# Half-row input matmuls of two chunks paired on the two halves of the TensorE array, with the work ordered in pairs of chunks

## The edit

Before, the term with `win_rest_lo` is one matmul of 128 rows per chunk. Now it takes only the 64 rows of `in_rest` hi: the product of the two lo parts of the rest is left out. The even chunk's weights lie in rows 0 to 63 of `win_rest_lo`, the odd chunk's in rows 64 to 127, and the rest's hi part lies twice, in `in_rest` rows 0 to 63 and in a new tile `in_low` rows 64 to 127. `rest_pairs` issues two matmuls of 64 rows by 128 columns, one on each half of the array's rows, into two PSUM banks, ahead of the other four input matmuls of each of the two chunks. So 20 matmuls of 128 rows per pair of chunks become 18 of 128 rows and 2 of 64 rows. The order on TensorE is now by pairs: the inputs of a pair, then the outputs of the pair two before it. `act` goes from 2 to 4 buffers, `g_hi` and `g_lo` from 4 to 8; ScalarE writes `in_low` in one more instruction per tile and block, and GpSimd makes `win_rest_lo` in two instructions of 64 rows each. The other hunks renumber waits and buffers to fit.

```diff
-LAG = 3
-RING = LAG + 1
-ACT_RING = 2
+GROUP = 2
+AHEAD = 2
+RING = GROUP * AHEAD
+G_RING = 2 * RING
...
-        win_rest_lo = [sb(f"win_rest_lo{m}", [P, F], F32R) for m in (A, B)]
+        win_rest_lo = [sb(f"win_rest_lo{m}", [P, CHUNKS // 2, P], F32R) for m in (A, B)]
...
         def _(pe):
-            def up(m, c, n, tile, first=False, last=False):
+            def rest_pairs(m, k, n, tile, first=False, last=False):
+
+                i, before = source(m, tile, last)
+                if first and k * GROUP % QC == 0:
+                    pe.wait_ge(w_lo_ready, 5 * (k * GROUP // QC) + 3)
+                if k == 0:
+                    pe.wait_ge(in_hi_ready[i], 3 * before + 3)
+                    pe.wait_ge(in_lo_ready[i], 2 * before + 2)
+                if k >= AHEAD or not first_phase(n, k * GROUP):
+                    pe.wait_ge(act_ready, n - RING + GROUP)
+                h = k % AHEAD * GROUP
+                nc.tensor.matmul(h_ps[h][:, :], win_rest_lo[m][0:REST, k, :], in_rest[i][0:REST, :],
+                                 start=True, stop=False)
+                nc.tensor.matmul(h_ps[h + 1][:, :], win_rest_lo[m][REST:P, k, :], in_low[i][REST:P, :],
+                                 start=True, stop=False)
+
+            def up(m, c, tile, last=False):
 
                 f = slice(c * P, (c + 1) * P)
                 h = h_ps[c % RING][:, :]
-                i, before = source(m, tile, last)
-                if first and c % QC == 0:
-                    pe.wait_ge(w_lo_ready, 4 * (c // QC) + 2)
-                if c == 0:
-                    pe.wait_ge(in_hi_ready[i], 2 * before + 2)
-                    pe.wait_ge(in_lo_ready[i], 2 * before + 2)
-                if c >= RING or not first_phase(n, c):
-                    pe.wait_ge(act_ready, n - RING + 1)
-                nc.tensor.matmul(h, win_lo[m][:, f], in_hi[i][:, :], start=True, stop=False)
+                i, _ = source(m, tile, last)
+                nc.tensor.matmul(h, win_lo[m][:, f], in_hi[i][:, :], start=False, stop=False)
                 nc.tensor.matmul(h, win_hi[m][:, f], in_hi[i][:, :], start=False, stop=False)
                 nc.tensor.matmul(h, win_hi[m][:, f], in_lo[i][:, :], start=False, stop=False)
-                nc.tensor.matmul(h, win_rest_lo[m][:, f], in_rest[i][:, :], start=False, stop=False)
                 nc.tensor.matmul(h, win_rest_hi[m][:, f], in_rest[i][:, :], start=False,
                                  stop=True).then_inc(h_ready, 1)
 
+            def ups(m, k, n, tile, first=False, last=False):
+
+                rest_pairs(m, k, n, tile, first, last)
+                for c in range(k * GROUP, (k + 1) * GROUP):
+                    up(m, c, tile, last)
+
...
             def phase(m, n0, tile, then=None, first=False, last=False):
 
 
-                for c in range(CHUNKS):
-                    ahead = c + LAG
-                    if ahead < CHUNKS:
-                        up(m, ahead, n0 + ahead, tile, first, last)
+                for k in range(GROUPS):
+                    ahead = n0 + (k + AHEAD) * GROUP
+                    if k + AHEAD < GROUPS:
+                        ups(m, k + AHEAD, ahead, tile, first, last)
                     elif then:
-                        then(ahead - CHUNKS, n0 + ahead)
-                    down(m, c, n0 + c, tile, first, last)
+                        then(k + AHEAD - GROUPS, ahead)
+                    for c in range(k * GROUP, (k + 1) * GROUP):
+                        down(m, c, n0 + c, tile, first, last)
 
 
             pe.wait_ge(w_hi_ready, 1)
             for _ in range(WARM_UP):
                 nc.tensor.matmul(y_ps[A][:, :], win_hi[A][:, 0:P], win_hi[A][:, 0:QC * P], start=True, stop=True)
-            for c in range(LAG):
-                up(A, c, c, 0, first=True)
-            phase(A, 0, 0, lambda c, n: up(A, c, n, 1), first=True)
-            phase(A, CHUNKS, 1, lambda c, n: (pe.wait_ge(w_lo_ready, 8 * QUARTERS),
-                                              up(B, c, n, 0)))
+            for k in range(AHEAD):
+                ups(A, k, k * GROUP, 0, first=True)
+            phase(A, 0, 0, lambda k, n: ups(A, k, n, 1), first=True)
+            phase(A, CHUNKS, 1, lambda k, n: (pe.wait_ge(w_lo_ready, 10 * QUARTERS), ups(B, k, n, 0)))
             with pe.Fori(0, tiles - 2) as t:
                 n0 = 2 * CHUNKS * t + 2 * CHUNKS
-                phase(B, n0, t, lambda c, n: up(A, c, n, t + 2))
-                phase(A, n0 + CHUNKS, t + 2, lambda c, n: up(B, c, n, t + 1))
+                phase(B, n0, t, lambda k, n: ups(A, k, n, t + 2))
+                phase(A, n0 + CHUNKS, t + 2, lambda k, n: ups(B, k, n, t + 1))
             n0 = 2 * CHUNKS * (tiles - 1)
-            phase(B, n0, tiles - 2, lambda c, n: up(B, c, n, tiles - 1, last=True))
+            phase(B, n0, tiles - 2, lambda k, n: ups(B, k, n, tiles - 1, last=True))
             phase(B, n0 + CHUNKS, tiles - 1, last=True)
...
                 nc.scalar.activation(in_rest[i][0:REST, :], rest[:, :], ACT.Copy).then_inc(in_hi_ready[i], 1)
+                nc.scalar.activation(in_low[i][REST:P, :], rest[:, :], ACT.Copy).then_inc(in_hi_ready[i], 1)
...
                 nc.gpsimd.tensor_tensor(win_lo[m][:, cols], stage_in[s][:, :], win_hi[m][:, cols].bitcast(F32),
                                         ALU.subtract).then_inc(w_lo_ready, 1)
                 gp.wait_ge(w_hi_ready, 3 * q + 2)
-                nc.gpsimd.tensor_tensor(win_rest_lo[m][:, cols], stage_rest[s][:, :],
-                                        win_rest_hi[m][:, cols].bitcast(F32), ALU.subtract).then_inc(w_lo_ready, 1)
+                pairs = slice(qm * QC // 2, (qm + 1) * QC // 2)
+                rest = stage_rest[s][:, :].rearrange("r (c two p) -> r c two p", two=2, p=P)
+                rest_hi = win_rest_hi[m][:, cols].bitcast(F32).rearrange("r (c two p) -> r c two p", two=2, p=P)
+                for odd, rows in enumerate((slice(0, REST), slice(REST, P))):
+                    gp.wait_ge(w_lo_ready, 5 * q + 1 + odd)
+                    nc.gpsimd.tensor_tensor(win_rest_lo[m][rows, pairs, :], rest[rows, :, odd, :],
+                                            rest_hi[rows, :, odd, :], ALU.subtract).then_inc(w_lo_ready, 1)
                 gp.wait_ge(w_hi_ready, 3 * q + 3)
+                gp.wait_ge(w_lo_ready, 5 * q + 3)
```

More of the change, by code:

```diff
@@ L47, in build @@
     QC = CHUNKS // QUARTERS
-    assert width == TAPS - 1 + TILE and 2 * REST == P and CHUNKS % RING == 0 and tiles >= 4
+    GROUPS = CHUNKS // GROUP
+    assert width == TAPS - 1 + TILE and 2 * REST == P and CHUNKS % G_RING == 0 and tiles >= 4 and QC % GROUP == 0
     with ExitStack() as ctx:
@@ L91, in build @@
         in_rest = [sb(f"in_rest{i}", [P, TILE], F32R) for i in range(2)]
-        act = sb("act", [P, ACT_RING, TILE])
+        in_low = [sb(f"in_low{i}", [P, TILE], F32R) for i in range(2)]
+        act = sb("act", [P, RING, TILE])
         g = sb("g", [P, RING, TILE])
-        g_hi = sb("g_hi", [P, RING, TILE], F32R)
-        g_lo = sb("g_lo", [P, RING, TILE], F32R)
+        g_hi = sb("g_hi", [P, G_RING, TILE], F32R)
+        g_lo = sb("g_lo", [P, G_RING, TILE], F32R)
         y = [sb(f"y{m}", [P, TILE]) for m in (A, B)]
@@ L170, in load_quarter @@
                 if q >= 2:
-                    sp.wait_ge(w_lo_ready, 4 * (q - 1))
+                    sp.wait_ge(w_lo_ready, 5 * (q - 1))
                 sp.dma_start(stage_in[s][:, :], w_in[m][0:P, cols]).then_inc(stage_loaded[s], 16)
@@ L222, in up @@
                 nc.tensor.matmul(h, win_rest_hi[m][:, f], in_rest[i][:, :], start=False,
                                  stop=True).then_inc(h_ready, 1)
+            def ups(m, k, n, tile, first=False, last=False):
+                rest_pairs(m, k, n, tile, first, last)
+                for c in range(k * GROUP, (k + 1) * GROUP):
+                    up(m, c, tile, last)
             def down(m, c, n, tile, first=False, last=False):
                 w_hi, w_rest, w_lo = (wout[m][:, c, k * P:(k + 1) * P] for k in range(3))
-                hi, lo = g_hi[:, c % RING, :], g_lo[:, c % RING, :]
+                hi, lo = g_hi[:, c % G_RING, :], g_lo[:, c % G_RING, :]
@@ L231, in down @@
                 if first and c % QC == 0:
-                    pe.wait_ge(w_lo_ready, 4 * (c // QC) + 4)
+                    pe.wait_ge(w_lo_ready, 5 * (c // QC) + 5)
                 if c == 0 and emptied(m, tile, last):
@@ L287, in activate @@
                 sc.wait_ge(h_ready, n + 1)
-                if c >= ACT_RING or not first_phase(n, c):
-                    sc.wait_ge(g_ready, n - ACT_RING + 1)
-                nc.scalar.activation(act[:, c % ACT_RING, :], h_ps[c % RING][:, :],
+                if c >= RING or not first_phase(n, c):
+                    sc.wait_ge(g_ready, n - RING + 1)
+                nc.scalar.activation(act[:, c % RING, :], h_ps[c % RING][:, :],
                                      ACT.Relu if m == A else ACT.Copy).then_inc(act_ready, 1)
@@ L295, in round_hi @@
```

(14 more changed lines are left out.)

## What the kernel has to compute

```python
# _attn_ref: softmax over 7 taps per head, then a causal weighted sum of 7 neighbouring tokens
out = np.einsum('hk,bskhg->bshg', w, x_unf)
...
def _moe_ref(x, w_in, w_out):
    h = x @ w_in                 # 192 -> 2048
    r = np.maximum(h, 0.0)
    return (r * r) @ w_out       # 2048 -> 192
...
def _moe2_ref(x, w_in, w_out):
    h = x @ w_in
    return np.maximum(0.01 * h, h) @ w_out
...
x = attn_out.reshape(B * S, D)   # 16384 x 192
x = _moe_ref(x=x, **moe_kwargs)
return _moe2_ref(x=x, **moe2_kwargs)
```

## The kernel as it stood

| | |
|---|---|
| time, median of 3 | 2363.09 us (2362.44 to 2365.78) |
| span of the profiled execution | 2360.8 us |
| TensorE matmul (PE) busy | 2334.7 us, 99%, 10260 matmuls |
| TensorE weight load (PEld) busy | 1928.3 us, 82% |
| VectorE (DVE) busy | 1741.3 us, 74% |
| ScalarE (ACT) busy | 1297.4 us, 55% |
| GpSimd (POOL) busy | 59.7 us, 3%, all in the first 120 us |
| chain that ended last | PE 96%, DVE 1%, issue 1% |
| VectorE, one `g_lo` / one `g` of block A / of block B | 690 / 709 / 690 ns |
| ScalarE, one `act` / one `g_hi` / one `in_rest` of 64 rows | 598 / 623 / 618 ns |
| GpSimd, one `win_rest_lo`, 128x512, eight in all | 1454 ns |
| longest sum of waits on PE | 10.1 us before the first matmul; `y_rest_ps` L239 for `g_lo`, 9.7 us |

### Its profile

One profiled execution on the slowest core, in us unless ns is written; L12 is line 12 of the kernel. 1 busy time (PEld: TensorE's weight loads), 2 busy tenths in 40 slices (PEclk: granted clock), 3 DMA queues, 4 the chain that ended last, 5 costly groups with the idle time before them and its releaser, 6 DMA issues.

```text
span 2360.8 us, 33130 instructions
## 1 busy us (share of the span) xinstructions
PE 2334.7 (99%) x10260; PEld 1928.3 (82%) x10260; DVE 1741.3 (74%) x2697; ACT 1297.4 (55%) x2331; POOL 59.7 (3%) x36
## 2 busy tenths in 40 slices
PE   6999999999999999999999999999999999999999
PEld 4788888888888888888888888888888888888887
DVE  8777777677777777777777767777777777777765
ACT  5555555555555555555555555555555555555554
POOL 7200000000000000000000000000000000000000
PEclk9999999999999999999999999999999999999999
DMA  3100000000000000000000000000000000000000
GB/s 107 39 14 13 0 13 13 13 13 10 4 13 13 13 13 0 13 13 13 13 0 13 13 13 13 13 0 13 13 13 13 0 13 13 13 13 4 10 7 14
DMA packets 21152, 32.86 MB, mean 14 GB/s; under 512 B 2705, under 2 KB 6801, under 8 KB 21137
## 3 DMA queue, kind: packets, MB, share of 16 engines
q1 hardware_dynamic: 20992, 32.66, 4.7%
q10 hardware_dynamic: 144, 0.01, 0.0%
HBM read 20.08 MB, written 12.58 MB: 14 GB/s over the span
## 4 chain that ended last, share of the span: by engine, by line
PE 96%; DVE 1%; issue 1%; ACT 0%; DMA 0%; POOL 0%; SPq 0%; ACTq 0%
PE y_rest_ps L239 10%; PE y_ps L241 10%; PE y_ps L240 10%; PE y_ps L236 10%; PE y_rest_ps L237 10%; PE h_ps L222 10%; PE h_ps L221 10%; PE h_ps L220 10%; PE h_ps L219 10%; PE h_ps L218 10%; DVE g_lo L459 0%; DMA stage_out<-w_out_a 0%; DVE g L452 0%; DVE conv_rest L431 0%; POOL win_lo L381 0%
## 5 line engine op out<-in xcount | busy, mean ns | idle before, releaser
L290 ACT ACTIVATE act<-h_ps 128x512 f32<-128x512 f32 x1024 | 612.3, 598 | 1022.9 <-PE h_ps L222 1015.9
L459 DVE TENSOR_TENSOR g_lo<-g,g_hi 128x512 fp32r<-128x512 f32 x1024 | 706.5, 690 | 0.1
L452 DVE TENSOR_TENSOR g<-act 128x512 f32<-128x512 f32 x512 | 362.8, 709 | 425.9 <-ACT act L290 424.9
L298 ACT ACTIVATE g_hi<-g 128x512 fp32r<-128x512 f32 x1024 | 638.0, 623 | 18.0 <-DVE g L452 17.8
L454 DVE SCALAR_TENSOR_TENSOR g<-act 128x512 f32<-128x512 f32 x512 | 353.1, 690 | 182.7 <-ACT act L290 179.9
L239 PE MATMUL y_rest_ps<-g_lo,wout 128*128 128x512 f32 x1024 | 399.8, 390 | 9.7 <-DVE g_lo L459 9.7
L218 PE MATMUL h_ps<-in_hi,win_lo 128*128 128x512 f32 x1024 | 399.0, 390 | 1.0 <-DVE in_rest L442 1.0
L236 PE MATMUL y_ps<-g_hi,wout 128*128 128x512 f32 x1024 | 398.7, 389 | 0.8 <-ACT g_hi L298 0.8
L241 PE MATMUL y_ps<-g_hi,wout 128*128 128x512 f32 x1024 | 398.9, 390 | 0.0
L221 PE MATMUL h_ps<-in_rest,win_rest_lo 128*128 128x512 f32 x1024 | 398.9, 390 | 0.0
L220 PE MATMUL h_ps<-in_lo,win_hi 128*128 128x512 f32 x1024 | 398.8, 390 | 0.0
(11 more groups left out here) (41 smaller groups left out, 1276.5 us busy)
## 6 DMA issues: line engine op xcount, KB each, us to landing
x_raw<-x_tiles SPq DMA_DIRECT2D x32, 259.0 KB, 2.9
out_tiles<-y SPq DMA_DIRECT2D x32, 256.0 KB, 2.0
x_raw_rest<-x_tiles SPq DMA_DIRECT2D x32, 129.5 KB, 2.9
out_tiles<-y_rest SPq DMA_DIRECT2D x32, 128.0 KB, 2.3
stage_out<-w_out_a SPq DMA_DIRECT2D x4, 384.0 KB, 5.0
stage_out<-w_out_b SPq DMA_DIRECT2D x4, 384.0 KB, 4.2
stage_in<-w_in_a SPq DMA_DIRECT2D x4, 256.0 KB, 3.5
stage_rest<-w_in_a SPq DMA_DIRECT2D x8, 128.0 KB, 3.8
```

The lines of the kernel that those rows point to most:

```text
L298: nc.scalar.activation(g_hi[:, c % RING, :], g[:, c % RING, :], ACT.Copy).then_inc(g_hi_ready, 1)
L459: nc.vector.tensor_tensor(g_lo[:, c % RING, :], g[:, c % RING, :], g_hi[:, c % RING, :].bitcast(F32), ALU.subtract).then_inc(g_lo_ready, 1)
```

## Measured

The edit cost 4.2% of the run time.

The changed kernel takes 2462.96 us (median; 2461.1 to 2464.55) against 2363.51 us for the kernel before in the same runs: ratio 1.0417, 95% interval 1.0404 to 1.0429. It is 99.5 us slower, which is 194 ns for each of the 512 pairs of chunks.

The account below looks back on a forecast made before the run. TensorE was taken to bound the kernel. Of one 227 ns matmul slot saved per pair of chunks, 162 ns were taken as kept after load and switch costs: 83 us over 512 pairs, giving 2280 us, range 2247 to 2380 us.

Parts of the forecast that it names:

- TensorE sets the time, one matmul each 227 ns: Steady stretch: TensorE bounds the kernel, starting 4414 matmuls in 1000 us, one each 226.6 ns, with no idle time.
- The order and the added work on other engines cost nothing: VectorE and ScalarE have room; added ScalarE work is 40 us on an engine with over 1000 us idle; GpSimd few us.
- The two half-row matmuls run at the same time: In each pair of chunks, simultaneous halves save one 226.6 ns slot: 512 slots, 116 us, 2247 us at best.
- The fear that the pair's two weight loads run one behind the other: At each pair, serial loads start the second half up to 149 ns late, saving only 77 ns: 39 us, 2324 us.
- The failed step: At each pair's switches to halves and back: possible cost twice, taken as 162 ns kept of 227, 83 us in all.
- the way to the other side: Both switches per pair wait for the array to empty, 163 ns each: loses 326 to gain 227, 2414 us; slower 0.26.
- The strongest case against: The same emptying at both switches per pair, 163 ns each, 326 lost against 227 gained: 2414 us; slower 0.26.

## Review

### Why the prediction was wrong

The prediction was 2280 us, a range of 2247 to 2380 us, and faster at 0.68. The measured time is 2463 us.

**The main cause.** Call it an excursion when TensorE goes from whole-array (128-row) to half-array (64-row) matmuls and back. One costs about 400 ns, and the pair of half-row matmuls in it saves only 227 ns, one matmul slot. In the kernel before, with a single 64-row matmul per chunk in place of the 128-row one and nothing else changed, the time rose from 2363 to 2765 us: 393 ns for each of 1024 excursions, with nothing saved. In the changed kernel there are 512, each saving one slot of 227 ns: 512 x (0.393 - 0.227) us is 85 us; with about 23 ns per pair that the input matmuls behind the pair lose, 12 us, it is 97 of the measured 99.5 us.

**TensorE sets the time, one matmul each 227 ns: right.** It is busy 99% of the span before and after, and the changed order with whole-row matmuls starts 4413 matmuls in 1000 us at the full clock, against 4414 before.

**The order and the added work on other engines cost nothing: right.** With whole-row matmuls in the changed order the kernel took 2360.0 us.

**The two half-row matmuls run at the same time: right.** Their starts are 3 ns apart on average, and with both on the same half the kernel took 2575.7 us, 220 ns more per pair. The Trainium skill (TensorE: Matmul & The Clock Gate, Part 3) gives a distance of about 4 ns for matmuls on different row groups; the trace agrees.

**The fear that the pair's two weight loads run one behind the other: wrong, but harmless.** The prediction allowed for a second half that starts 149 ns late, so that a pair saves only 77 ns and the kernel takes 2324 us. The two loads start together, so nothing of this kind happens.

**The failed step** is the term "Going from whole array to halves and back may also cost something twice per pair. I take 162 ns kept of 227 per pair, 83 us." The excursion was left without a price of its own, and a net gain was written down in its place; the 162 ns are worked out from no line of the profile. The only price that the profile before offered, 163 ns to empty the array, twice, already turned the gain into a loss. The prediction held that case as the way to the other side, at 2414 us, and gave it only 0.26, though no line of the profile spoke for a cheaper switch. Measured per excursion, with one 64-row matmul per chunk in the kernel before: 92 ns more between the last whole matmul and the half-row one, 202 ns more from there to the next whole one, and 107 ns more behind that, 400 ns in all against the 326 of that case and the 65 that the forecast left for it (227 - 162).

**The strongest case against was too mild, by 49 us.** It took each of the two switches as 163 ns of emptying (a matmul's record of 390 ns less the 227 ns between starts) and weight loads as hidden throughout. But a load is hidden only if it can start during the matmul before it, and across a switch it starts within 2 ns of its own matmul, where loads inside the stream start at least 223 ns ahead of theirs. With the pair issued twice in a row the parts can be read one by one, over the normal 227 ns: 92 ns ahead of the first pair; 108 ns from the first pair to the second, where the shape doesn't change and only the first pair's exposed load is left; 99 ns from the second pair to the first whole matmul; and 112 ns behind that one, for its exposed load. So what comes ahead of a switched matmul costs 92 to 99 ns and not 163, and the loads that the prediction took as hidden add 108 and 112 ns. That the first part is the emptying of the array is an inference: the profile models where matmuls end, and no run separates the emptying from another cost of the switch. The Trainium skill (TensorEngine Tiling, Key Properties) says that changing the tiling mode drains TensorE; the traces agree in that nothing of the other shape starts until 318 ns after the start of the last matmul of 512 columns, and they show the exposed load beside it. Of the 49 us, 400 ns in place of 326 are 38 us, and the 12 us lost by the input matmuls behind the pair cover the rest.

**What is left open.** In the changed kernel five distances between whole-row input matmuls behind the excursion are 2 to 7 ns longer than 227 ns, 12 us in all. With two 96-row matmuls per pair of chunks, which pay no excursion, eleven distances from the first of them on differ, ten longer by 2 to 9 ns, 31 us in all. The loss does not depend on which matmul begins the sum, since with the pair moved behind the first whole matmuls the kernel still took 2463.05 us. And it is not there behind a lone 64-row matmul per chunk with one more input matmul and then output matmuls following it: there every distance outside the excursion is 227 ns. Its cause was not found.

### What to carry to other kernels

Count excursions into another array shape, not half-row matmuls: here one costs 400 ns, and each pair of half-row matmuls inside it saves 227 ns, so one pair per excursion lost 99 us, two about broke even (2359.5 us), and three excursions per 16 chunks with three, three and two pairs won 1.4% on the kernel before (2332.0 us). What limited the number here is the PSUM banks that can be open at once: six came from letting both blocks share one set of output banks. Keep work without hurry out of the bursts in which those banks must be emptied: in the same grouping, convolution instructions moved out of the first chunks of a phase on VectorE (and an input split by one chunk with them) took the time from 2361.6 to 2332.0 us.

When no line of the profile shows the deciding term of a sum, take the nearest line as its price, and forecast the sign that this gives.

### What the hardware showed that was not expected

- Across a change between whole-array and half-row matmuls the weight load is not pulled ahead: it starts within 2 ns of its own matmul. Inside either shape it is hidden: a second half-row pair costs 232 ns.
- One lone 64-row matmul among the ten of a chunk, in place of a 128-row one, makes this kernel, which is bound by TensorE, slower by 393 ns each, though it does less work. Matmuls of 96 rows cost about 30 ns each, and those of 128 rows nothing.
- Most of the cost does not depend on the pair's length: with 128 instead of 512 columns only 168 of the 430 ns from the pair to the next matmul went.
